# A recurrence, a gated layer and a Fourier mixer in one kernel: part of the last DFT step formed by parity of position

### What is the reference?

```python
# 1: per batch and head (8 heads of 48), 768 positions
state = alpha[:, :, t, :, None] * state + einsum('bhd,bhe->bhde', k[:, :, t], v[:, :, t])
y[:, :, t] = einsum('bhd,bhde->bhe', q[:, :, t], state)
# 2: 5-tap causal convolution as a gate
gate = sigmoid(sum_k conv_w[k] * xp[:, k:k + S, :]);  g = gate * (x @ w_val);  x2 = g @ w_out
# 3: 2-D DFT, layer norm, two-layer network
X = np.fft.fft(x2, axis=1)          # over the 768 positions
X = np.fft.fft(X, axis=2)           # over the 384 features
u = x2 + np.real(X)
un = (u - mean) / sqrt(var + 1e-6)
out = u + relu(un @ w_ch1) @ w_ch2
```

### What does the change do?

Blocks 1 and 2 of the last DFT step (256 of the 384 rows) are no longer formed by pq 1 and pq 2 but together.

- Order of positions (`position_of_row`): rows 0 to 383 hold block by block: block 0 the middle positions, 64 even (position 0 first) and then 64 odd; block 1 the positions 2, 4, ..., 128 and then 1, 3, ..., 127; block 2 the positions 382, 380, ..., 256 and then 383, 381, ..., 257. Row r of block 2 is 384 minus row r of block 1. The folds write in this order: four VectorE instructions (2, 126, 128 and 128 elements), with steps of 2 and -2 elements in what they read.
- `pqo` computes for the 128 output positions of block 1 the sum over even input positions (rows 0 to 63 of the three blocks) into the bank of the step `pqe`, and the sum over odd ones (rows 64 to 127) into its own bank: for each of 18 (weight, operand) pairs one matmul of 64 rows to the one bank and one of 64 rows to the other, and the two one-row matmuls to the even bank: 38 matmuls in place of 40. Even plus odd is the result for block 1; even minus odd is the result for block 2 (with the sine's sign turned).
- `comb`: ScalarE copies the odd bank into the new SBUF tile `both` (128 x 2 x 194), and VectorE forms even + odd and even - odd there. `pair` 1 and 2 read `both` where they read the banks of pq 1 and pq 2; block 2 has the signs of its sine part turned.
- `cos` and `nsin` keep 256 of their 384 columns, so their loads and their splits have 768 elements a partition instead of 1152.
- Order: pqe and pqo stand where pq 1 stood, comb where pq 2 stood, behind zsum 2. In the first batch `whi` of w_ch2's first third moves ahead of pq 0 and its `wlo` ahead of zdif 2, and `scale` behind zdif 2.

```diff
@@ front
     if b == 0:
-        sch += [("wlo", 0, WN.index("w1"), 0)] + attention(n, 0, "inv")
+        sch += [("wlo", 0, WN.index("w1"), 0)] + attention(n, 0, "inv") + [("whi", 0, WN.index("w2"), 0)]
...
-    sch += [("inverse", b, 0, 0), ("norm", b, 0, 0), ("norm", b, 1, 0), ("pq", b, 1, 0), ("zdif", b, 2, 0)]
+    sch += [("inverse", b, 0, 0), ("norm", b, 0, 0), ("norm", b, 1, 0), ("pqe", b, 0, 0), ("pqo", b, 0, 0)]
     if b == 0:
-        sch += attention(n, 0, "scale") + [("whi", 0, WN.index("w2"), 0), ("wlo", 0, WN.index("w2"), 0)]
-    return sch + [("t", b, 0, 0), ("t", b, 1, 0), ("zsum", b, 2, 0), ("pq", b, 2, 0)]
+        sch += [("wlo", 0, WN.index("w2"), 0)]
+    sch += [("zdif", b, 2, 0)]
+    if b == 0:
+        sch += attention(n, 0, "scale")
+    return sch + [("t", b, 0, 0), ("t", b, 1, 0), ("zsum", b, 2, 0), ("comb", b, 0, 0)]
@@ bank_plan
-                   ("zsum", 1, 0): 1, ("pq", 1, 0): 3, ("zdif", 2, 0): 2, ("zsum", 2, 0): 2, ("pq", 2, 0): 4}
+                   ("zsum", 1, 0): 1, ("pqe", 0, 0): 3, ("pqo", 0, 0): 4, ("zdif", 2, 0): 2, ("zsum", 2, 0): 2}
@@ weights
-        WEIGHTS = [("wval", D), ("wout", D), ("cos", HALF), ("nsin", HALF), ("w1", FF), ("w2", NF * D // K)]
+        WEIGHTS = [("wval", D), ("wout", D), ("cos", 2 * 128), ("nsin", 2 * 128), ("w1", FF), ("w2", NF * D // K)]
@@ scalar
+                elif kind == "comb":
+                    odd = ("pqo", b, 0, 0)
+                    act.wait_ge(s_unit, done(odd))
+                    act.activation(both[:, 1], bank[BANK[odd]][:, :].rearrange("p (i n) -> p i n", i=2)[:, :, 0:NC],
+                                   ACT.Copy).then_inc(s_odd, 1)
@@ vector, fold
-                dve.tensor_tensor(raw[:, m, 0:1], gate[:, m, 0:1], gate[:, m, HALF:HALF + 1], op)
-                dve.tensor_tensor(raw[:, m, 1:HALF], gate[:, m, 1:HALF], gate[:, m, S - 1:HALF:-1],
+                g = gate[:, m, :]
+                dve.tensor_tensor(raw[:, m, 0:128:64], g[:, 0:130:129], g[:, HALF:HALF + 256:255], op)
+                dve.tensor_tensor(halves(raw[:, m, 0:128])[:, :, 1:64], parity(g[:, 130:256]), parity(g[:, 638:512:-1]), op)
+                dve.tensor_tensor(halves(raw[:, m, 128:256])[:, ::-1, :], parity(g[:, 1:129]), parity(g[:, 767:639:-1]), op)
+                dve.tensor_tensor(halves(raw[:, m, 256:384])[:, ::-1, :], parity(g[:, 383:255:-1]), parity(g[:, 385:513]),
                                   op).then_inc(s_fold, 1)
@@ vector
+            def combine(w):
+                _, pb, _, _ = w
+                dve.wait_ge(s_unit, done(("pqo", pb, 0, 0)))
+                dve.wait_ge(s_odd, pb + 1)
+                even = bank[BANK["pqe", pb, 0, 0]][:, :].rearrange("p (i n) -> p i n", i=2)[:, :, 0:NC]
+                dve.tensor_tensor(both[:, 0], even, both[:, 1], ALU.add).then_inc(s_both, 1)
+                dve.tensor_tensor(both[:, 1], even, both[:, 1], ALU.subtract).then_inc(s_read, 1)
@@ vector, pair
+                    cos_, sin_ = both[:, m - 1, 0, :], both[:, m - 1, 1, :]
+                    dve.wait_ge(s_both, pb + 1)
+                    dve.wait_ge(s_read, read(("pqo", pb, 0, 0)))
+                same, mirror = (ALU.subtract, ALU.add) if m == 2 else (ALU.add, ALU.subtract)
...
@@ tensor
+                elif kind == "pqo":
+                    near = slice(128, 256)
+                    even, odd = bank[BANK["pqe", b, 0, 0]], ps
+                    for first, name, high, lo in ((0, "cos", U_hi, U_lo), (ODD, "nsin", V_hi, V_lo)):
+                        at_ = slice(first, first + NC)
+                        mms = [(l, r, k_) for k_ in range(K)
+                               for l, r in ((w_hi[name], high), (w_hi[name], lo), (w_lo[name], high))]
+                        for x, (l, r, k_) in enumerate(mms):
+                            for rows, dst in ((slice(0, 64), even), (slice(64, 128), odd)):
+                                tail = name == "cos" and dst is even
+                                last = pe.matmul(dst[:, at_], l[rows, k_, near], r[rows, k_, :], start=(x == 0),
+                                                 stop=(x == len(mms) - 1 and not tail))
...
+                        if name == "cos":
+                            pe.matmul(even[:, at_], oddr[0:1, near], first_hi[0:1, :], start=False, stop=False)
+                            pe.matmul(even[:, at_], oddr[0:1, near], first_lo[0:1, :], start=False, stop=True)
@@ host
+def position_of_row():
+    r = np.arange(64)
+    middle = [np.where(r == 0, 0, 128 + 2 * r), 129 + 2 * r]
+    near, far = [2 + 2 * r, 1 + 2 * r], [382 - 2 * r, 383 - 2 * r]
+    return np.concatenate(middle + near + far)
```

More of the change, by code:

```diff
@@ L196 @@
 assert len(set(SCHEDULE)) == len(SCHEDULE)
-UNIT_KINDS = ("val", "v", "zdif", "u", "zsum", "oddrow", "pq", "t", "h", "out", "tapj", "wd", "wdl")
+UNIT_KINDS = ("val", "v", "zdif", "u", "zsum", "oddrow", "pq", "pqe", "pqo", "t", "h", "out", "tapj", "wd", "wdl")
 def order_of(*kinds):
-    return {w: j for j, w in enumerate(w for w in SCHEDULE if w[0] in kinds)}
+    return {w: j for j, w in enumerate(w for w in SCHEDULE if w[0] in kinds and not (w[0] == "pair" and w[2] > 0))}
 UNIT_AT = order_of(*UNIT_KINDS)
@@ L209 @@
 AREAD_AT = order_of(*ACT_READ)
-READS = {"pair": "pq", "vlo": "v"}
+READS = {"pair": "pq", "vlo": "v", "comb": "pqo"}
 DREAD_AT = {(READS.get(w[0], w[0]),) + w[1:]: j
-            for w, j in order_of("val", "u", "vlo", "oddrow", "pair", "t", "h", "out").items()}
+            for w, j in order_of("val", "u", "vlo", "oddrow", "pair", "comb", "t", "h", "out").items()}
+for b_ in range(B):
+    DREAD_AT["pqe", b_, 0, 0] = DREAD_AT["pqo", b_, 0, 0]
 WHI_AT, WLO_AT = order_of("whi"), order_of("wlo")
@@ L341, in build @@
         un = sb("un", [128, K, D])
+        both = sb("both", [128, 2, 2, NC])
         stats = sb("stats", [128, 2, 6])
@@ L438, in build @@
         s_eo = sem("eo_steps")
+        s_both = sem("parities_added")
+        s_odd = sem("odd_part_copied")
         s_var = sem("variance_ready")
@@ L641, in fold, with parity, halves @@
                 dve.wait_ge(s_read, read(("val", pb, m, 1)))
-                dve.tensor_tensor(raw[:, m, 0:1], gate[:, m, 0:1], gate[:, m, HALF:HALF + 1], op)
-                dve.tensor_tensor(raw[:, m, 1:HALF], gate[:, m, 1:HALF], gate[:, m, S - 1:HALF:-1],
+                def parity(t):
+                    return t.rearrange("p (r q) -> p q r", q=2)
+                def halves(t):
+                    return t.rearrange("p (q r) -> p q r", q=2)
+                g = gate[:, m, :]
[3 more added lines that the diff above has]
+                dve.tensor_tensor(halves(raw[:, m, 256:384])[:, ::-1, :], parity(g[:, 383:255:-1]), parity(g[:, 385:513]),
                                   op).then_inc(s_fold, 1)
@@ L650, in fold_low @@
                 dve.tensor_tensor(lo[:, m, :], raw[:, m, :], high[:, m, :].bitcast(F32), ALU.subtract).then_inc(s_flo, 1)
-            def pair(w):
-                _, pb, m, _ = w
-                ps = bank[BANK[w]]
+            def combine(w):
[5 more added lines that the diff above has]
+                dve.tensor_tensor(both[:, 1], even, both[:, 1], ALU.subtract).then_inc(s_read, 1)
@@ L656, in pair @@
+            def pair(pb, m):
                 zs, zd = u[:, 2 * m + 1, :], u[:, 2 * m + 2, :]
-                eo = (3 * K + 2) * pb + 3 * m + (2 if m else 0)
+                eo = 13 * pb + (5 + 4 * (m - 1) if m else 0)
                 dve.wait_ge(s_aread, aread(("zsum", pb, m, 0)))
-                dve.wait_ge(s_unit, done(w))
-                dve.tensor_tensor(zs[:, 0:MID + 1], ps[:, 0:MID + 1], zs[:, 0:MID + 1], ALU.add).then_inc(s_eo, 1)
-                dve.tensor_tensor(zs[:, MID + 1:D], ps[:, MID - 1:0:-1], zs[:, MID + 1:D], ALU.add).then_inc(s_eo, 1)
@@ L662, in pair @@
[L662 to L666, removed]
-                if m == 0:
+                if m == 0:
+                    ps = bank[BANK["pq", pb, 0, 0]]
+                    cos_, sin_ = ps[:, 0:NC], ps[:, ODD:ODD + NC]
+                    dve.wait_ge(s_unit, done(("pq", pb, 0, 0)))
+                else:
+                    cos_, sin_ = both[:, m - 1, 0, :], both[:, m - 1, 1, :]
+                    dve.wait_ge(s_both, pb + 1)
+                    dve.wait_ge(s_read, read(("pqo", pb, 0, 0)))
@@ new lines, in pair @@
+                same, mirror = (ALU.subtract, ALU.add) if m == 2 else (ALU.add, ALU.subtract)
+                dve.tensor_tensor(zs[:, 0:MID + 1], cos_[:, 0:MID + 1], zs[:, 0:MID + 1], ALU.add).then_inc(s_eo, 1)
+                dve.tensor_tensor(zs[:, MID + 1:D], cos_[:, MID - 1:0:-1], zs[:, MID + 1:D], ALU.add).then_inc(s_eo, 1)
+                dve.tensor_tensor(zd[:, 0:MID + 1], zd[:, 0:MID + 1], sin_[:, 0:MID + 1], same).then_inc(s_eo, 1)
+                last = dve.tensor_tensor(zd[:, MID + 1:D], zd[:, MID + 1:D], sin_[:, MID - 1:0:-1], mirror)
@@ L668, in pair @@
+                if m == 0:
+                    last.then_inc(s_read, 1)
```

(27 more changed lines are left out.)

### What does the profiler show before the change?

How to read it: one execution, slowest core, us unless ns; L and a number is a source line. 1 busy time by engine, 2 the same in 40 slices (tenths; PEclk the granted TensorE clock), 3 DMA queues, 4 the chain that set the end, 5 groups by cost and what they waited for, 6 DMA issues and landing times.

```text
span 596.6 us, 12364 instructions
## 1 busy us (share of the span) xinstructions
PE 581.7 (98%) x5181; PEld 553.2 (93%) x5181; DVE 393.9 (66%) x835; ACT 198.1 (33%) x437; POOL 14.0 (2%) x31
## 2 busy tenths in 40 slices
PE   7999999999999999999999999999999999999996
PEld 6788999999999999999999999999999999999996
DVE  7579987978948674886947467687855573442221
ACT  5343445424243143324143134222433234222210
POOL 0000000000000000000000000000000000000000
PEclk8999999999999999999999999999999999999999
DMA  7667001232222002033202002033100000000000
GB/s 270 218 220 332 1 18 53 69 113 70 76 73 70 26 3 68 20 120 96 69 11 86 28 2 69 1 89 96 52 1 28 1 27 1 1 2 27 3 25 26
DMA packets 16857, 38.23 MB, mean 64 GB/s; under 512 B 2337, under 2 KB 5410, under 8 KB 16546
## 3 DMA queue, kind: packets, MB, share of 16 engines
q1 hardware_dynamic: 14976, 32.71, 16.5%
q0 software_dynamic: 1536, 4.72, 2.2%
q10 hardware_dynamic: 290, 0.01, 0.0%
HBM read 32.71 MB, written 4.72 MB: 63 GB/s over the span
## 4 chain that ended last, share of the span: by engine, by line
PE 91%; DVE 3%; ACT 2%; issue 2%; DMA 1%; POOL 0%; ACTq 0%; DVEq 0%
PE bank L854 47%; PE bank L939 24%; PE evens L886 4%; PE sums L895 3%; PE bank L965 2%; PE evens L911 2%; PE evens L919 2%; PE evens L924 2%; PE bank L1028 1%; PE bank L1002 1%; PE sums L881 1%; PE bank L971 1%; DVE unT_lo L635 1%; ACT diag L545 1%; PE evens L914 1%
## 5 line engine op out<-in xcount | busy, mean ns | idle before, releaser
L836 DVE SCALAR_TENSOR_TENSOR h_lo<-bank,h_hi 128x256 fp32r<-128x256 f32 x144 | 60.5, 421 | 116.7 <-ACT h_hi L628 113.6
L854 PE MATMUL bank<-unT_hi,w_hi 128*128 128x256 f32 x432 | 125.4, 290 | 2.3 <-DVE unT_lo L635 2.2
L854 PE MATMUL bank<-unT_lo,w_hi 128*128 128x256 f32 x432 | 122.0, 282 | 0.0
L854 PE MATMUL bank<-unT_hi,w_lo 128*128 128x256 f32 x432 | 121.6, 281 | 0.0
L628 ACT ACTIVATE h_hi<-bank 128x256 fp32r<-128x256 f32 x144 | 54.9, 381 | 185.6 <-PE bank L854 185.6
L939 PE MATMUL bank<-w_hi,h_hi 128*128 128x384 f32 x288 | 99.3, 345 | 0.0
L939 PE MATMUL bank<-w_lo,h_hi 128*128 128x384 f32 x288 | 97.7, 339 | 0.0
L939 PE MATMUL bank<-w_hi,h_lo 128*128 128x384 f32 x288 | 97.2, 338 | 0.0
L854 PEld LDWEIGHTS bank<-unT_hi,w_hi 128*128 128x128 f32 x432 | 81.2, 188 | 8.5 <-DVE unT_lo L635 4.5
L854 PEld LDWEIGHTS bank<-unT_hi,w_lo 128*128 128x128 f32 x432 | 81.6, 189 | 0.0
L854 PEld LDWEIGHTS bank<-unT_lo,w_hi 128*128 128x128 f32 x432 | 81.4, 189 | 0.0
(11 more groups left out here) (159 smaller groups left out, 1102.6 us busy)
## 6 DMA issues: line engine op xcount, KB each, us to landing
a_in<-in_alpha_dram SPq DMA_DIRECT2D x24, 258.5 KB, 2.7
q_in<-in_q_dram SPq DMA_DIRECT2D x24, 256.0 KB, 2.8
k_in<-in_k_dram SPq DMA_DIRECT2D x24, 256.0 KB, 3.2
v_in<-in_v_dram SPq DMA_DIRECT2D x24, 224.0 KB, 3.4
w_raw<-in_w_dram SPq DMA_DIRECT2D x2, 2304.0 KB, 11.5
out_dram<-u POOLq DMA_DIRECT2D x24, 192.0 KB, 2.3
dftd<-in_dft_d_dram SPq DMA_DIRECT2D x1, 582.0 KB, 5.8
woutT<-in_w_out_t_dram SPq DMA_DIRECT2D x1, 576.0 KB, 6.8
```

What stands on the lines that cost most here:

```text
L836: dve.scalar_tensor_tensor(h_lo[:, f % HBUF, :], ps[:, 0:GW], 0.0, h_hi[:, f % HBUF, :].bitcast(F32), ALU.max, ALU.subtract).then_inc(s_re ...
L854: last = pe.matmul(ps, l, r, start=(i == 0), stop=(i == len(mms) - 1))
```

### What were the times without the change?

| | |
|---|---|
| median of three runs | 596.6 us |
| profiled execution, its own time | 598.3 us |
| profiled execution, span from first to last instruction | 596.6 us |
| mean granted TensorE clock | 0.995 |
| matmul / weight load / VectorE / ScalarE busy | 98% / 93% / 66% / 33% |
| instructions | 12364 |

### What was expected?

TensorE, with matmuls busy 98% of the span, was taken as the bound. Savings of 8.5 - 1.1 - 0.35 + 0.25 = 7.3 us, called 7.4, took 596.6 to 589.2 us; range 587.5 to 591, with part overlap 587.2 to 593.

### Did it help?

New time over old: 0.9877, so faster.

The changed kernel takes 589.81 us (median of four runs, 588.78 to 591.47) against 596.66 us before (median of four, 596.46 to 599.72); the ratio is 0.9877 with a 95% interval of 0.9853 to 0.9901. Forecast were 589.2 us.

The account below looks back on a forecast made before the run.

Parts of the forecast that it names:

- Matmuls: On TensorE, 5.10 us a batch of pq 1 and 2 replaced by 2.98: 8.5 us saved over four batches.
- The rival of part overlap: In pqo, the halves run beside each other only in part: 1.5 us a batch saved, 591.8 us; chance 0.10.
- Folds: On VectorE, four instructions a fold at full speed delay `v` 0.2 us in four batches, `u` 0.15 in two: 1.1 us.
- Combining: Behind zsum 2, comb delays `h` 0's low part; `h` 2 waits 0.35 us in the last batch, scores hide it elsewhere.
- T + 2.1: When VectorE finishes comb, T being the start of the first matmul of `h` 0; its low part waits for that.
- First batch: Start of the first batch: shorter splits of cos and nsin remove a wait of pq 0, a gain of 0.25 us.
- the nsin wait: In the first batch, pq 0 waits for the splitting of nsin; claimed to disappear, gaining 0.25 us.
- a sign of being wrong: `h` 0 waiting for L635, listed among the observations that would show the forecast wrong.
- the margin of 0.2 us: Ahead of `h` 0, between the end of t's low parts and zsum 2's end; claimed kept, cost 0.
- Sum: Whole kernel: 8.5 - 1.1 - 0.35 + 0.25 = 7.3 us saved, called 7.4 with roundings of the pq distances.
- The slower rival: In pqo, every matmul in the other half costs a change, some 0.2 us for each of 36: 608 us; chance 0.05.
- The serial one: In pqo, the halves don't overlap: 5.02 us a batch, nothing saved, 597.5 us; chance 0.03.

Follow-up runs that it names:

- two experiments: The changed kernel with the old two-instruction folds: 588.00 us; the kernel before with only the parity order and its four-instruction folds: 597.78 us.
- the halves in turn: Changed kernel with pqo's nine lower-half matmuls issued before its nine upper-half ones, for cosine and sine, instead of alternating: 595.30 us, ratio 0.9984.
- the kernel with comb early: Changed kernel with comb moved ahead of zdif 2 in batches 1 to 3, batch 0 as it was: 588.70 us, ratio 0.9858.

### Why was the prediction right?

- *Matmuls*: 2.98 us a batch forecast for pqo with entering and leaving, 2.95 measured, so 8.6 us over four batches against 8.5. The scores, 48 rows in another format and with fewer columns, were the right rows to read it from. The rival of part overlap, with its 3.07 times for four tiles in the Trainium skill (TensorE: Matmul & The Clock Gate, "Measured speedup vs the span model"), would have made 591.8; the trace doesn't agree, a pair comes every 0.112 us, as one matmul does.
- *Folds*: 1.1 us forecast, 1.15 and 1.11 measured by two experiments. The parts were shifted: `v` costs 0.14 us in four batches (0.2 forecast), `u` 0.26 in two (0.15), and the two errors cancel. That reads with a step of 2 run at full speed was a guess, since the backward read that the prediction leaned on has a step of one element; it came true.
- *Combining*: 0.35 forecast; `h` 2 of the last batch starts 0.34 us later after `h` 0 than before. The MLP as a whole lost 0.26, because the distances behind `h` 2 shrank by 0.08, and taking comb away from there gave back 0.34. The middle batches are unchanged, covered by the scores. The mechanism and its time (T + 2.1) were right; the 0.08 was the mis-sized part.
- *First batch*: +0.25 forecast for the nsin wait, which is gone. Waits for the norm of some 0.3 us went as well and 0.23 us ahead of `h` 0 came; both lay in the -0.4 to +0.4 that I left open. But `h` 0 waits there for the low part of t, which was named as a sign of being wrong: the margin of 0.2 us, priced at no cost, did not hold in this batch, where `scale` now stands ahead of that low part on VectorE. With `scale` behind t 1 the wait is gone.
- *Sum*: 7.4 us forecast from the trace, 7.62 found from the second val unit on.
- *The 0.6 us that the median lies over the forecast* are not in the stretches that the change touches most. What the prediction had no term for is the start: it carried the span's difference over to the medians as if the start were fixed, and it moved by 0.8 us in the profile. That the median came within 0.6 us of the forecast all the same is in part luck, since in both groups half of the changed kernel's runs lie 1.6 us or more above its fastest.
- *The slower rival*, a change of rows for each matmul, did not come up: a change of rows costs 0.1 us ahead of it and 0.1 behind, and nothing comes up within a block of pairs. The serial one came up where it was built: with both matmuls on the same half a batch takes 4.76 + 0.2 = 4.96 us at full clock, against the 5.02 given for it.

### What carries over to other kernels?

Where a contraction can be cut into two sums that are both wanted (even and odd, for sum and difference), put them on the two halves of the rows, into different banks, issued by turns; it halved the matmul time here for a fixed price of 0.2 us on the way in and 0.2 on the way out, so gather short blocks and put one-row matmuls at their edge. Look first for a place in the same trace where such pairs already run. When a gain is near 1%, split the time at a point behind the start and compare stretches: here they repeat to 0.06 us, while the runs of one kernel spread over 3.

### What did the runs show of the hardware that I had not expected?

- Matmuls on the upper half of the rows started three places ahead of program order beside those on the lower half (84.05 and 84.06 us in the run with the halves in turn). That is inferred from the distances (0.01 us, where matmuls on one half are 0.11 apart); the records don't name the half.
- With the upper half of the rows idle in pqo, the granted clock fell to 0.5 in pqo or just behind it in all four batches, though TensorE was never without a matmul; with the same 36 matmuls over all rows it stayed at 1.0. With the halves in turn it fell behind one pqo of four.
- With the start's clock the first stretch goes from 58.3 to 60.9 us. With eight more warm-up matmuls the runs spread over 0.14 us and not 3.1, but the kernel with comb early spread over 0.16 with the short warm-up. Whether the longer warm-up is the cause was not settled by five runs.
